# Transposing u by VectorE blocks and two DMA hops in place of TensorE, with three tiles in flight

## The edit

`transpose_u` goes. In its place DVE transposes each 32x32 block of u within itself (`turn_blocks`, to `u_blk`), SP writes the result to a DRAM buffer `u_dram` (`spill`, 512 KB), and reads it back in four DMAs of 128 KB (`regroup`), each for 32 partitions, so that features stand on partitions (`u_ff`). A partition then holds 4 x 256 columns: token block j, feature chunk q, token r in the block. `high` and `low` read this from SBUF, 1024 columns in one instruction each, and write them in the order that `project` reads. Partition 32a + c of chunk q is feature 256a + 32q + c, so the rows of `w_out` and `g_ln` are laid out on the host in that order.

Since the way is longer, three tiles are in flight instead of two. h takes three pairs of PSUM banks (the two of the transposes are among them), `u_ff` has three buffers, the row statistics `st` six, and a loop body covers six tiles (`CYCLE`); four passes run in the loop and one pass on each side is written out. PE does hidden(t+3), project(t); DVE does max_h(t+3), low(t), times_exp(t+3), turn_blocks(t+3); ACT does scaled_out(t-1), exp_h(t+3), high(t+1), square(t+3). `project` waits once for `u_hi` and once for `u_lo`, not per half.

```diff
+        u_blk = [qbuf[:, (s + 1) * FF:(s + 2) * FF] for s in range(2)]
+        u_ff = [kbuf[:, 2 * FF:3 * FF], kbuf[:, 3 * FF:4 * FF], vbuf[:, 3 * FF:4 * FF]]
+        GB, BLK, AHEAD, CYCLE = ...
...
 @block.sync
+            def spill(m, x):
+                sp.wait_ge(blk_ready, tile(m, x + 1))
+                sp.dma_start(u_dram[bass.ds(tile(m, x), 1)].rearrange("o p n -> p (o n)"), u_blk[x % 2])\
+                  .then_inc(blk_out[x % 2], 16)
+            def regroup(m, x):
+                sp.wait_ge(blk_out[x % 2], 16 * nth(m, x, 2))
+                grouped = u_dram[bass.ds(tile(m, x), 1)].rearrange("o (j c) (a e) -> c (o j) a e", j=GB, a=GB)
+                for a in range(GB):
+                    sp.dma_start(u_ff[x % 3][32 * a:32 * a + 32, :].rearrange("c (j e) -> c j e", j=GB),
+                                 grouped[:, :, a, :]).then_inc(uff_in[x % 3], 16)
...
+            with sp.Fori(1, TILES // CYCLE - 1) as m:
+                for x in range(CYCLE):
+                    store(m, x - 1)
+                    regroup(m, x + 2)
+                    spill(m, x + 3)
...
 @block.gpsimd
-                if freed:
-                    pool.wait_ge(y_ready, t - 1)
...
 @block.tensor
-            def transpose_u(t, s, bank_free):
-                pe.wait_ge(u_ready, t + 1)
...
+            for x in range(AHEAD):
+                hidden(0, x, False)
...
+            with pe.Fori(1, TILES // CYCLE - 1) as m:
+                for x in range(CYCLE):
+                    hidden(m, x + AHEAD)
+                    project(m, x)
...
 @block.scalar
+            def high(m, x):
+                act.wait_ge(uff_in[x % 3], 16 * GB * nth(m, x, 3))
+                nc.scalar.activation(u_hi[x % 2][:, :, :].rearrange("p q (j r) -> p q j r", j=GB),
+                                     u_ff[x % 3].rearrange("p (j q r) -> p q j r", j=GB, q=FC), ACT.Copy)\
+                  .then_inc(hi_ready, 1)
...
+            for x in range(AHEAD):
+                exp_h(0, x)
+                square(0, x)
+            high(0, 0)
...
+            with act.Fori(1, TILES // CYCLE - 1) as m:
+                for x in range(CYCLE):
+                    scaled_out(m, x - 1)
+                    exp_h(m, x + AHEAD)
+                    high(m, x + 1)
+                    square(m, x + AHEAD)
...
 @block.vector
+            def turn_blocks(m, x, freed=True):
+                dve.wait_ge(u_ready, tile(m, x + 1))
+                if freed:
+                    dve.wait_ge(blk_out[x % 2], 16 * (nth(m, x, 2) - 1))
+                nc.vector.transpose(u_blk[x % 2], u_sb[x % 2]).then_inc(blk_ready, 1)
+            def low(m, x):
+                dve.wait_ge(hi_ready, tile(m, x + 1))
+                by_chunk = [y[x % 2][:, :, :].rearrange("p q (j r) -> p q j r", j=GB) for y in (u_lo, u_hi)]
+                nc.vector.tensor_tensor(by_chunk[0], u_ff[x % 3].rearrange("p (j q r) -> p q j r", j=GB, q=FC),
+                                        by_chunk[1].bitcast(F32), ALU.subtract).then_inc(lo_ready, 1)
...
-        "w_out": moe2_w_out.reshape(FC, P, DM).transpose(1, 0, 2).reshape(P, 4096),
-        "g_ln": moe2_g_ln.reshape(FC, P).transpose(1, 0),
+        "w_out": moe2_w_out.reshape(4, FC, 32, DM).transpose(0, 2, 1, 3).reshape(P, 4096),
+        "g_ln": moe2_g_ln.reshape(4, FC, 32).transpose(0, 2, 1).reshape(P, FC),
```

More of the change, by code:

```diff
@@ L45, with build @@
 VERY_LOW = -3.0e38
-def build(nc, q, k, v, p, phi, w1, w2, w_in, w_out, g_ln, out):
+def build(nc, q, k, v, p, phi, w1, w2, w_in, w_out, g_ln, u_dram, out):
     ctx = ExitStack()
@@ L367, in _ @@
+            for x in range(CYCLE):
+                row_scale(0, x)
+                c_copy(0, x + 2)
+            with pool.Fori(1, TILES // CYCLE - 1) as m:
+                for x in range(CYCLE):
+                    row_scale(m, x)
+                    c_copy(m, x + 2)
+            m = TILES // CYCLE - 1
+            for x in range(CYCLE):
+                row_scale(m, x)
+                if x + 2 < CYCLE:
+                    c_copy(m, x + 2)
         @block.tensor
@@ L727, in project @@
[L727 to L740, removed]
+                    nc.tensor.matmul(ps[:, bank, :], u_hi[buf][:, fc, :], wo_hi[:, fc, :], start=fc == 0, stop=False)
@@ L741, in project @@
+                    nc.tensor.matmul(ps[:, bank, :], u_hi[buf][:, fc, :], wo_lo[:, fc, :], start=False, stop=False)
+                pe.wait_ge(lo_ready, tile(m, x + 1))
+                for fc in range(FC):
+                    last = nc.tensor.matmul(ps[:, bank, :], u_lo[buf][:, fc, :], wo_hi[:, fc, :],
+                                            start=False, stop=fc == FC - 1)
                 last.then_inc(o_psum, 1)
@@ L891, in square @@
[L891 to L902, removed]
@@ new lines, in _ @@
+            high(0, 0)
+            for x in range(CYCLE):
+                if x:
+                    scaled_out(0, x - 1, x > 2)
+                exp_h(0, x + AHEAD)
+                high(0, x + 1)
+                square(0, x + AHEAD)
+            with act.Fori(1, TILES // CYCLE - 1) as m:
+                for x in range(CYCLE):
+                    scaled_out(m, x - 1)
+                    exp_h(m, x + AHEAD)
+                    high(m, x + 1)
+                    square(m, x + AHEAD)
+            m = TILES // CYCLE - 1
@@ L935, in _ @@
+            for x in range(CYCLE):
+                scaled_out(m, x - 1)
+                if x + AHEAD < CYCLE:
+                    exp_h(m, x + AHEAD)
+                if x + 1 < CYCLE:
+                    high(m, x + 1)
+                if x + AHEAD < CYCLE:
+                    square(m, x + AHEAD)
+            scaled_out(m, CYCLE - 1)
         @block.vector
@@ new lines, in low @@
+            def low(m, x):
[3 more added lines that the diff above has]
+                                        by_chunk[1].bitcast(F32), ALU.subtract).then_inc(lo_ready, 1)
+            for x in range(AHEAD):
+                max_h(0, x)
+                times_exp(0, x, x >= 2)
+                turn_blocks(0, x, x >= 2)
@@ new lines, in _ @@
+            for x in range(CYCLE):
+                max_h(0, x + AHEAD)
+                low(0, x)
+                times_exp(0, x + AHEAD)
+                turn_blocks(0, x + AHEAD)
+            with dve.Fori(1, TILES // CYCLE - 1) as m:
+                for x in range(CYCLE):
+                    max_h(m, x + AHEAD)
+                    low(m, x)
+                    times_exp(m, x + AHEAD)
+                    turn_blocks(m, x + AHEAD)
+            m = TILES // CYCLE - 1
+            for x in range(CYCLE):
+                if x + AHEAD < CYCLE:
+                    max_h(m, x + AHEAD)
+                low(m, x)
+                if x + AHEAD < CYCLE:
+                    times_exp(m, x + AHEAD)
+                    turn_blocks(m, x + AHEAD)
```

208 lines of the change are left out of this document (92 added, 116 removed).

## The program it belongs to

```python
def _moe2_ref(x, w_in, w_out, g_ln):          # x: 4608 tokens x 512
    h = x @ w_in                              # 4608 x 1024
    e = np.exp(h - h.max(-1, keepdims=True))
    sm = e / (e.sum(-1, keepdims=True) + 1e-09)
    solu = h * sm
    mu, var = solu.mean(-1, keepdims=True), solu.var(-1, keepdims=True)
    ln = (solu - mu) / np.sqrt(var + 1e-06) * g_ln
    return ln @ w_out                         # 4608 x 512
```

## Baseline

| | |
|---|---|
| median of 3 runs | 501.12 us |
| span of the profiled execution, first to last instruction | 497.4 us |
| launch and end around the span, against the median | 3.7 us |
| the stage of 36 tiles in that span | from 240.8 us |
| last product ends | 494.0 us |
| PE busy, weight loads beside it | 433.7 us, 332.3 us |
| DVE, ACT, POOL busy | 256.2, 218.1, 96.8 us |
| moved by DMA | 76.42 MB |

### Profiler output for the unedited kernel

One profiled execution on the slowest core, in us unless ns is written; L12 is line 12 of the kernel. 1 busy time (PEld: TensorE's weight loads), 2 busy tenths in 40 slices (PEclk: granted clock), 3 DMA queues, 4 the chain that ended last, 5 costly groups with the idle time before them and its releaser, 6 DMA issues.

```text
span 497.4 us, 9727 instructions
## 1 busy us (share of the span) xinstructions
PE 433.7 (87%) x3584; PEld 332.3 (67%) x3584; DVE 256.2 (52%) x421; ACT 218.1 (44%) x402; POOL 96.8 (19%) x316
## 2 busy tenths in 40 slices
PE   3774988888789679886499999999999999999997
PEld 2453757656658333544287888888888888888885
DVE  2459378577555464400555455554455554455540
ACT  1431442542532320300346556655556655556651
POOL 0015101201201200000032332223332223332230
PEclk9997799599799899989889999999999999999999
DMA  8999541850698449996000110011110011110011
GB/s 310 377 424 398 211 192 41 339 184 7 257 430 351 169 163 398 431 423 279 0 22 22 43 42 33 31 42 42 42 42 31 32 42 42 42 42 30 33 43 63
DMA packets 14038, 76.42 MB, mean 154 GB/s; under 512 B 1344, under 2 KB 1984, under 8 KB 10688
## 3 DMA queue, kind: packets, MB, share of 16 engines
q1 hardware_dynamic: 14016, 76.10, 38.6%
HBM read 66.65 MB, written 9.44 MB: 153 GB/s over the span
## 4 chain that ended last, share of the span: by engine, by line
PE 54%; issue 30%; DMA 7%; POOL 4%; DVE 2%; ACT 2%; SPq 0%; POOLq 0%; DVEq 0%
PE ps L734 13%; PE ps L735 13%; PE ps L739 13%; PE ps L722 6%; DMA wslots<-w 5%; POOL arena L312 4%; PE ps L713 3%; PE ps L653 3%; DMA gl<-g_ln 2%; PE ps L697 1%; ACT kbuf L888 0%; DVE st L1167 0%; PE ps L661 0%; ACT arena L865 0%; PE ps L680 0%
## 5 line engine op out<-in xcount | busy, mean ns | idle before, releaser
L734 PE MATMUL ps<-wo_hi,u_hi 128*128 128x512 f32 x288 | 116.2, 404 | 0.9 <-ACT u_hi L882 0.9
L735 PE MATMUL ps<-wo_lo,u_hi 128*128 128x512 f32 x288 | 113.1, 393 | 0.0
L1167 DVE TENSOR_REDUCE st<-ps 128x1 f32<-128x1024 f32 x36 | 44.1, 1224 | 96.7 <-PE ps L713 96.7
L894 ACT ACTIVATE vbuf<-vbuf,st 128x1024 f32<-128x1024 f32 x36 | 41.5, 1152 | 78.4 <-POOL st L341 78.4
L739 PE MATMUL ps<-wo_hi,u_lo 128*128 128x512 f32 x288 | 71.1, 389 | 0.0
L734 PEld LDWEIGHTS ps<-wo_hi,u_hi 128*128 128x128 f32 x288 | 54.8, 190 | 11.8 <-ACT u_hi L882 1.5
L735 PEld LDWEIGHTS ps<-wo_lo,u_hi 128*128 128x128 f32 x288 | 54.8, 190 | 10.2
L739 PEld LDWEIGHTS ps<-wo_hi,u_lo 128*128 128x128 f32 x288 | 54.1, 188 | 11.2
L1175 DVE SCALAR_TENSOR_TENSOR vbuf<-ps,kbuf 128x1024 f32<-128x1024 f32 x36 | 44.1, 1225 | 11.7 <-ACT kbuf L888 11.7
L446 PE MATMUL ps<-ppT,qbuf 128*128 128x64 f32 (+1 forms) x320 | 37.1, 281 | 13.0 <-DVE arena L983 11.0
L1182 DVE TENSOR_TENSOR u_lo<-ps,u_hi 128x512 fp32r<-128x512 f32 x72 | 46.1, 681 | 3.9 <-ACT u_hi L882 3.8
(11 more groups left out here) (146 smaller groups left out, 530.4 us busy)
## 6 DMA issues: line engine op xcount, KB each, us to landing
wslots<-w SPq DMA_DIRECT2D x7, 2048.0 KB, 18.1
kbuf<-k SPq DMA_DIRECT2D x8, 1152.0 KB, 8.3
vbuf<-v SPq DMA_DIRECT2D x4, 2304.0 KB, 10.6
qbuf<-q SPq DMA_DIRECT2D x4, 2304.0 KB, 9.4
out<-qbuf SPq DMA_DIRECT2D x36, 256.0 KB, 2.0
arena<-w SPq DMA_DIRECT2D x3, 2048.0 KB, 16.7
kbuf<-w SPq DMA_DIRECT2D x2, 2048.0 KB, 22.0
vbuf<-w SPq DMA_DIRECT2D x2, 2048.0 KB, 17.1
```

What stands on the lines that cost most here:

```text
L734: nc.tensor.matmul(ps[:, 6 + s, :], u_hi[s][:, fc, :], wo_hi[:, fc, :], start=fc == 0, stop=False)
L735: nc.tensor.matmul(ps[:, 6 + s, :], u_hi[s][:, fc, :], wo_lo[:, fc, :], start=False, stop=False)
L894: nc.scalar.activation(sq_sb, u_sb[s], ACT.Square, bias=st[:, s, 4:5], accum_out=st[:, s, 3:4])\
L1167: nc.vector.tensor_reduce(st[:, s, 0:1], ps[:, 2 * s:2 * s + 2, :], AX.XY, ALU.max, negate=True)\
```

## Expected

The loop was taken as bound by PE alone: first project ending at 266.0, plus 189.4 for 32 tiles and 16.4 for three, gives 471.8, 22.2 us less; so 501.12 - 22.2 = 479 us, range 473 to 493.

## Measured

The edit saved 4.3% of the run time.

The changed kernel took 480.75 us in the median of 4 runs (475.39 to 481.66), the kernel before 501.35 on the same chip: ratio 0.957, 95% interval 0.951 to 0.964. On another chip, in six runs beside eleven of before, it took 476.89 (476.01 to 478.19) against 500.29, ratio 0.952, interval 0.947 to 0.957. Two of those eleven ran slower at a lower granted clock; the median of the other nine is 500.05. The profiled execution has a span of 479.2 us and took 481.0 us.

The account below looks back on a forecast made before the run.

Parts of the forecast that it names:

- The bound and the gain per tile: In the loop, bound by PE alone: dropping the 0.87 us of transposes takes the tile from 6.79 to 5.92 us.
- Rival (d): In the loop, PE products slow to 0.25 us apart beside five times the DMA traffic; time 499 us; chance 0.05.
- The added work: Per tile on DVE, turn 1.22 us and low 1.2; on ACT, high 1.1; DVE then 4.9 and ACT 4.1 of 5.92.
- Rival (a): DVE becomes the bound because the turning costs double, 2.45 us; time 491 us; chance 0.09.
- S: Time of the spill, the 512 KB DMA to DRAM: taken as 2.7 us, bounds 2.0 and 4.0.
- R: Time of the four regroup DMAs, first issue to last landing: taken as 4.7 us, 3.8 at least if they overlap.
- rival (b): The four regroup DMAs follow one another, taking 8.4 us; time 492 us; chance 0.12.
- The formula that the prediction gives there: For regroup without overlap: about 2.0 us per DMA plus bytes at 436 GB/s, 9.2 us for four, 495 us whole.
- The filling: Before the loop: project(0) starts at 258.0, 9.8 us later than before, and takes 8.0 us at a partly low clock.
- The sum: End of the last product at 471.8 us instead of 494.03, so 22.2 us less.
- the rule for the slack of the round trip: In the loop, the tile stays 5.92 us while spill plus regroup is under 11.4; each us over costs a third.
- Rival (c): The round trip through DRAM bounds the loop and the kernel gets slower; 521 us at a 15 us trip; chance 0.08.

Follow-up runs that it names:

- e1: Changed kernel with eight transposes per tile, of the identity into the output bank, put back on PE; 507.22 us (2 runs), tile 6.80 us.
- e2: Changed kernel with the DVE turning done twice per tile, the first time into unused columns; 485.35 us (2 runs), tile 6.11 us.
- e6: Changed kernel with SP's first regroup issued ahead of the second spill; 478.78 us (2 runs), tile 5.89 us.
- e7: Changed kernel with regroup as eight DMAs of 64 KB instead of four of 128 KB; 507.77 us (1 run), tile 6.84 us.
- e3: Changed kernel with SP's regroup(t+2) issued behind spill(t+3) instead of ahead of it; 491.22 us (2 runs), tile 6.26 us.
- e4: Changed kernel with SP's regroup put behind spill(t+3) and made for tile t+1 instead of t+2; 692.79 us (2 runs), tile 12.36 us.
- e8: Changed kernel with tiles 0 to 2 transposed on PE and the DMA way from tile 3 on; 470.05 us (6 runs), tile 5.89 us.

## Looking back

### Why the prediction was right

- **The bound and the gain per tile**: 5.92 foretold, 5.89 measured; e1 gives the 0.9 back. Rival (d), slower products beside five times the DMA traffic, is out: they stay 0.227 apart with the DMA engines at 0.63.
- **The added work**: turn 1.22 foretold, 1.245 measured; low 1.2 and 1.21; high 1.1 and 1.05. Rival (a) did not come about; e2, which turns twice, puts its price at 8.6 us, where 12.5 was foretold.
- **The hops**: S 2.7 and 2.7. R was 4.7 foretold and 5.3 in the filling (262.49 - 257.21, one issue took 0.78), 4.2 in the loop (the last issue starts 1.5 us behind the first and lands after 2.7). The four overlap, so rival (b) is out. The formula that the prediction gives there from the Trainium skill (DMA: Bandwidth & Descriptors, Anatomy of one DMA) is on that page a fit for DMAs issued by GpSimd, which the prediction leaves out; here SP issues them, and 128 KB took 2.7 us in the loop against 2.3 by it.
- **The filling**: project(0) 16.4 us behind max_h(0) foretold, 16.7 measured; e6 confirms that SP's and ACT's limits stood within 0.7 us of each other. project(0) took 7.5 us, not 8.0: the low clock lasted 3.8 us into it, as before (3.4), not 6.2 from the first product.
- **The sum**: from max_h(0) to the last product 230.2 foretold, 229.1 measured. The gain there is 23.3 against 22.2, and 476.89 against 500.29 in the medians of one chip is 23.4 (23.2 against the 500.05). The smaller gain of the first comparison (20.6) comes with a head that was 5.3 us later in the profiled run. That the first median, 480.75, came within 2 us of the 479 foretold is therefore luck in part: the head alone moves single executions by more than that.

Three parts of it were wrong without touching the time.

First, the rule for the slack of the round trip (S + R under 11.4 us, beyond it a third of a us per tile) followed only the data of one tile to PE. By it e7 (S + R some 8 us) should have cost nothing and e3 at most 0.06 us per tile; they cost 0.95 and 0.37. There are two other loops, and both go through queues in order. One runs from the spill through the landing, high and what ACT has queued behind it to the next turn. In e4 it is 12.3 us over one tile, in e3 about 12.4 over two. In the changed kernel I estimate it from the same rows at some 14 us over three tiles, so that it has about as much to spare (3.7 us) as the way to PE was given; what makes it tight is fewer tiles of distance on SP. The other loop is SP's own: spill, its landing, four issues, 4.6 us (383.02 to 387.6), with a little over 1 us to spare. That is the tighter one.

Second, and from the same step, the prediction put SP's queue at about 3 of 5.92 us. It counted the issues alone (at 2.3 us for four, where 1.9 was measured) and put the wait for the spill's landing, which stands in this queue, at nothing; it is 2.3 us. Rival (c) was priced by the wrong rule, and it is much nearer than I gave: one tile less of distance on SP, or four more issues, bring it about.

Third, the 3.7 us that I put around the span are 1.8 (481.0 - 479.2, and 1.8 to 1.9 in all runs since). By this the profiled execution of before took 499.2 us, and the rest of the 3.7 is that it was shorter than the median of 501.12.

### What to carry to other kernels

Where the chain of waits is one engine without a gap, as here, work moved off it counts in full as long as no other loop comes first, and the price is in the filling of the deeper pipeline; the first tiles may then go the old, short way (e8: 6.8 us of the 10 that the filling cost). The slack of a long round trip is not its latency against the tiles in flight: walk every in-order queue that a step shares, count the tiles over which the walk closes, and divide; two delays in one such walk add up though each alone is nearly hidden. A queue that waits for a landing and then issues several DMAs pays both in series, so its time per tile is a bound like an engine's.

### What the runs showed that was not expected

- The head, the same code in all kernels, started the last stage anywhere from 240.2 to 247.8 us, with a mean granted clock over the first 240 us of 0.90 to 0.92 in executions that got there by 242.4, 0.89 to 0.91 in those at 243.4 to 243.9, and 0.86 to 0.87 in those at 246.9 and 247.8. These 7.6 us are about what e8 wins or e2 costs; parts of a profile should be compared from a common event. What sets the clock apart from run to run stays open.
- A regroup whose issue follows a spill directly lands later: 3.3 to 3.4 us in the median in e3 and e4, 2.7 in the changed kernel, where the spill has landed.
- Issues on SP of 64 KB and of 128 KB DMAs with two and four runs per partition take nearly the same (median 0.34 and 0.35 us, about 0.49 from start to start), so halving a DMA doubles its cost on the queue.
